# Token tiles of 384 and 512, three early attention units, six staging slots, and one VectorE pass fewer per step of layer 1

### What does this kernel compute?

```python
# q, k, v: (4, 8, 576, 64); chunks of 64 tokens attend only within themselves
scores = q_c @ k_c.T / sqrt(64)
attn = exp(scores - scores.max(-1)); attn = attn / (attn.sum(-1) + 1e-9)
x = (attn @ v_c) as (2304 tokens, 512)
h = x @ w_in;   r = maximum(h, 0);  g = s * (r * r) + b;      x = g @ w_out      # layer 1
h = x @ w2_in;  g = h * tanh(log1p(exp(h)));                  y = g @ w2_out     # layer 2
# w_in, w2_in: (512, 2048); w_out, w2_out: (2048, 512); float32 throughout
```

### What does the change do?

The five tiles become 384, 512, 512, 512 and 384 tokens, and layer 2 takes them in the order 1, 2, 3, 4, 0. Three attention units run ahead of the first tile, and the scores of the fourth too; the first filler falls from 18 matmuls to 9, and the fillers between the units are set anew. Layer 1's weight pieces go through six staging slots, four of them in the part of `acts` that is not yet in use; one piece instead of three is split ahead of the first step, the others one per step, on ScalarE behind the gate and ahead of the attention's work. In layer 1, square and scale become one VectorE instruction, and the bias is added where the high and low parts are made.

```diff
@@ -24,21 +24,21 @@
 PIECES = KF // 2
 SCALE = 1.0 / HEAD_DIM ** 0.5
 EPS = 1e-9
-WARM_UP = 18
-HOLD = 6
+WARM_UP = 9
 LAG1, LAG2 = 2, 3
 
 
-TILES = [(0, 256)] + [(256 + 512 * i, 512) for i in range(4)]
+TILES = [(0, 384)] + [(384 + 512 * i, 512) for i in range(3)] + [(1920, 384)]
 NT = len(TILES)
+LAYER2_ORDER = [1, 2, 3, 4, 0]
 MAXTOK = max(n for _, n in TILES)
-EARLY = 2
+EARLY = 3
 
 W_CAP = float(np.exp(20.0) * (np.exp(20.0) + 2.0))
 
 
 
-VALUES_STEP = dict(zip(range(EARLY, NATT), [3, 6, 10, 13] + [16 * t + f for t in (1, 2, 3) for f in (1, 5, 9, 13)]))
+VALUES_STEP = dict(zip(range(EARLY, NATT), [3, 6, 10, 13] + [16 * t + f for t in (1, 2) for f in (1, 5, 9, 13)] + [49, 55, 61]))
 SCORES_STEP = {k: VALUES_STEP.get(k - 1, 0) for k in VALUES_STEP}
 TRANSPOSE_STEP = {k: SCORES_STEP[k] + 2 for k in VALUES_STEP}
 SCORES_AT = {s: k for k, s in SCORES_STEP.items()}
@@ -50,16 +50,15 @@
 
 
 
-PIECE_ORDER = [("in", 0), ("out", 0), ("in", 1)]
+PIECE_ORDER = [("in", 0)]
 SPLIT_AT = {}
-for _f in range(KF - 2):
-    if _f % 2 == 0 and _f // 2 + 2 < PIECES:
-        SPLIT_AT[0, _f] = len(PIECE_ORDER)
-        PIECE_ORDER.append(("in", _f // 2 + 2))
-    if _f % 2 == 1:
-        SPLIT_AT[0, _f] = len(PIECE_ORDER)
-        PIECE_ORDER.append(("out", _f // 2 + 1))
-SPLIT_BEFORE = 3
+for _f in range(KF - 1):
+    SPLIT_AT[0, _f] = len(PIECE_ORDER)
+    if _f % 2 == 0 and _f // 2 + 1 < PIECES:
+        PIECE_ORDER.append(("in", _f // 2 + 1))
+    else:
+        PIECE_ORDER.append(("out", _f // 2))
+SPLIT_BEFORE = 1
 FIRST_OF_LAYER2 = len(PIECE_ORDER)
 for _f in range(2, KF):
     if _f % 2 == 0:
...
+
+RAW_SLOTS = 6
+RAW_SLOT = [i % RAW_SLOTS if i < FIRST_OF_LAYER2 else i % 2 if i < FIRST_BESIDE_MISH else 1
+            for i in range(len(PIECE_ORDER))]
 RAW_ROUND = [RAW_SLOT[:i + 1].count(RAW_SLOT[i]) for i in range(len(PIECE_ORDER))]
 RAW_BEFORE = [max((j for j in range(i) if RAW_SLOT[j] == RAW_SLOT[i]), default=None)
               for i in range(len(PIECE_ORDER))]
@@ -116,19 +118,24 @@
         att_words = 4 * half
         raw_at = 2 * MAXTOK + att_words
         area = sb("area", [P, raw_at + 2 * raw_words])
-        raw = area[:, raw_at:].rearrange("p (s n) -> p s n", s=2)
+        spare = TOKENS - (RAW_SLOTS - 2) * 2 * P
+        raw = [area[:, raw_at + i * raw_words:raw_at + (i + 1) * raw_words].rearrange("p (d n) -> p d n", d=KD)
+               for i in range(2)]
+        raw += [acts[:, :, spare + i * 2 * P:spare + (i + 1) * 2 * P] for i in range(RAW_SLOTS - 2)]
         hidden = area[:, 0:2 * MAXTOK].rearrange("p (s n) -> p s n", s=2)
-        early = acts[:, :, :].rearrange("p d n -> p (d n)")
-
-        def attention_set(words):
+
...
-                v=words[:, 2 * half:3 * half].rearrange("p (i n) -> p i n", i=BLOCKS),
-
-                probs=words[:, 3 * half:4 * half])
-
-        sets = [attention_set(area[:, 2 * MAXTOK:raw_at]),
-                attention_set(early[:, 0:att_words])]
+                qk=qk.rearrange("p (i n) -> p i n", i=2 * BLOCKS),
+                v=v.rearrange("p (i n) -> p i n", i=BLOCKS),
+
+                probs=probs)
+
+        own = area[:, 2 * MAXTOK:raw_at]
+        sets = [attention_set(own[:, 0:2 * half], own[:, 2 * half:3 * half], own[:, 3 * half:4 * half]),
+                attention_set(acts[:, 0, 0:2 * half], acts[:, 1, 0:half], acts[:, 2, 0:half]),
+                attention_set(acts[:, 3, 0:2 * half], acts[:, 1, half:2 * half], acts[:, 2, half:2 * half])]
+        assert 2 * half <= spare
 
         mish_e = area[:, 0:4 * MAXTOK].rearrange("p (s n) -> p s n", s=4)
         mish_den = area[:, 4 * MAXTOK:6 * MAXTOK].rearrange("p (s n) -> p s n", s=2)
...
 
         def values_of(which):
             return att_banks[which][:, :, 0:256].rearrange("p h (b t) -> p b h t", b=2)
...
@@ -194,12 +200,15 @@
         block = ctx.enter_context(nc.Block())
 
 
+        def tokens_of(T):
+            return T if T < NT else LAYER2_ORDER[T - NT]
+
         def cols_of(T):
-            at, count = TILES[T % NT]
+            at, count = TILES[tokens_of(T)]
             return slice(at, at + count)
 
...
             load_qk(0, 0)
             load_qk(1, 1)
             load_v(0, 0)
+            load_qk(2, 2)
             load_v(1, 1)
             load_piece(0)
+            load_v(2, 2)
+            load_qk(EARLY)
             load_piece(1)
+            load_piece(2)
             sp.dma_start(s_col[:, :], gate_scale).then_inc(cols_loaded, 16)
             sp.dma_start(b_col[:, :], gate_bias).then_inc(cols_loaded, 16)
-            load_qk(EARLY)
+            for i in range(3, RAW_SLOTS):
+                load_piece(i)
             load_v(EARLY)
             for i in range(SPLIT_BEFORE):
                 for j in LOADS_AFTER[i]:
...
                 s = scores_of(which)
                 for i in range(KD):
@@ -369,18 +385,25 @@
 
             pe.wait_ge(warm_zero, 1)
             hold_clock(WARM_UP)
-            for k in range(EARLY):
-                att_scores(k, k)
-                hold_clock(2 if k < EARLY - 1 else HOLD + 3)
+            att_scores(0, 0)
+            hold_clock(2)
+            att_scores(1, 1)
+            hold_clock(2)
+            att_scores(2, 2)
+            hold_clock(12)
             pe.wait_ge(ident_done, 1)
             att_transpose(0, 0)
-            hold_clock(HOLD - 1)
+            hold_clock(3)
             att_values(0, 0)
+            hold_clock(4)
+            att_transpose(1, 1)
+            hold_clock(4)
+            att_values(1, 1)
+            att_transpose(2, 2)
+            hold_clock(3)
+            att_values(2, 2)
+            att_scores(EARLY, 0)
             hold_clock(2)
-            att_transpose(1, 1)
-            hold_clock(HOLD - 1)
-            att_values(1, 1)
-            hold_clock(HOLD)
             for T in range(2 * NT):
                 lag = LAG1 if T < NT else LAG2
                 for f in range(KF):
@@ -388,7 +411,7 @@
                     up(T, f)
                     if step in VALUES_AT:
                         att_values(VALUES_AT[step])
-                    if step in SCORES_AT:
+                    if step > 0 and step in SCORES_AT:
                         att_scores(SCORES_AT[step])
                     if T == NT and f < LAG2:
                         if f < LAG1:
...
@@ -456,7 +480,8 @@
                 if n >= 2:
                     act.wait_ge(down_done, n - 1)
                 w = width(n // KF)
-                nc.scalar.activation(g_hi[:, n % 2, 0:w], hidden[:, n % 2, 0:w], ACT.Copy).then_inc(g_hi_done, 1)
+                nc.scalar.activation(g_hi[:, n % 2, 0:w], hidden[:, n % 2, 0:w], ACT.Identity,
+                                     bias=b_col[:, 0:1]).then_inc(g_hi_done, 1)
 
             def mish_hi(n):
                 act.wait_ge(gate_done, n + 1)
@@ -485,12 +510,14 @@
             att_exp(0, 0)
             att_exp(1, 1)
             att_copy(0, 0)
+            att_exp(2, 2)
+            x_hi_early(0)
             w_hi(0)
-            x_hi_early(0)
             att_copy(1, 1)
             x_hi_early(1)
-            w_hi(1)
-            w_hi(2)
+            att_copy(2, 2)
+            x_hi_early(2)
+            act.wait_ge(cols_loaded, 32)
             for T in range(NT):
                 for f in range(KF):
                     step = KF * T + f
@@ -504,11 +531,13 @@
                     if f == LAG1 - 1 and T > 0:
                         y_out(T - 1, 0)
                         y_out(T - 1, 2)
+                    if T == 0 and (T, f) in SPLIT_AT:
+                        w_hi(SPLIT_AT[T, f])
                     if step in SOFTMAX_AT:
                         att_exp(SOFTMAX_AT[step])
                     if step in TRANSPOSE_AT:
                         att_copy(TRANSPOSE_AT[step])
-                    if (T, f) in SPLIT_AT:
+                    if T > 0 and (T, f) in SPLIT_AT:
                         w_hi(SPLIT_AT[T, f])
             gate_hi(KF * NT - 1)
             exp_step(KF * NT)
...
@@ -603,21 +632,19 @@
                         dve.wait_ge(down_done, KF * (T + 1))
                     nc.vector.tensor_copy(acts[:, d, cols_of(T)], sums[:, d, 0:width(T)]).then_inc(y_dve, 1)
 
-            def square(n):
+
+            def scaled_square(n):
                 h = hidden[:, n % 2, 0:width(n // KF)]
                 dve.wait_ge(relu_done, n + 1)
-                nc.vector.tensor_tensor(h, h, h, ALU.mult).then_inc(square_done, 1)
-
-            def gate(n):
-                h = hidden[:, n % 2, 0:width(n // KF)]
-                dve.wait_ge(square_done, n + 1)
-                nc.vector.tensor_scalar(h, h, s_col[:, 0:1], b_col[:, 0:1], ALU.mult, ALU.add).then_inc(gate_done, 1)
+                nc.vector.scalar_tensor_tensor(out=h, in0=h, scalar=s_col[:, 0:1], in1=h,
+                                               op0=ALU.mult, op1=ALU.mult).then_inc(gate_done, 1)
 
             def gate_lo(n):
                 w = width(n // KF)
                 dve.wait_ge(g_hi_done, n + 1)
```

(68 more changed lines are left out.)

### What does the profiler show before the change?

The page is one execution under the profiler, slowest core; times in us unless marked ns, Lnnn a source line. Parts: engine busy times, 40 slices in busy tenths (PEclk is TensorE's granted clock), DMA queues, the critical chain, the costliest instruction groups (busy, mean ns, idle before and its releaser), DMA issues.

```text
span 849.5 us, 12487 instructions
## 1 busy us (share of the span) xinstructions
PE 836.3 (98%) x5111; PEld 705.1 (83%) x5111; DVE 567.5 (67%) x1005; ACT 347.5 (41%) x617; POOL 0.7 (0%) x6
## 2 busy tenths in 40 slices
PE   8899999999999999999999999999999999999997
PEld 7899888888888888888889988888888888888886
DVE  4987444554436434445568997778777877787775
ACT  3564222322223222333345564446444544455443
POOL 0000000000000000000000000000000000000000
PEclk9999999999999999999999999999999999999999
DMA  5663111111111000003320100000000000001001
GB/s 186 212 226 111 38 39 38 38 38 38 39 38 38 17 22 13 1 25 100 99 75 1 51 25 0 1 1 30 20 1 1 23 27 1 1 0 50 1 1 50
DMA packets 13017, 36.45 MB, mean 43 GB/s; under 512 B 1696, under 2 KB 2208, under 8 KB 12960
## 3 DMA queue, kind: packets, MB, share of 16 engines
q1 hardware_dynamic: 12960, 35.66, 12.3%
HBM read 30.93 MB, written 4.72 MB: 42 GB/s over the span
## 4 chain that ended last, share of the span: by engine, by line
PE 88%; DVE 8%; ACT 2%; DMA 1%; issue 0%; DVEq 0%; ACTq 0%
PE sums L359 14%; PE pre L339 14%; PE pre L341 14%; PE pre L340 14%; PE sums L361 14%; PE sums L360 14%; PE pre L310 1%; PE pre L368 1%; DMA area<-w_out_dram 1%; DVE down_lo L548 1%; PE pre L292 1%; DVE g_lo L625 1%; DVE area L658 1%; DVE area L665 1%; PE pre L284 1%; DVE up_lo L548 1%
## 5 line engine op out<-in xcount | busy, mean ns | idle before, releaser
L359 PE MATMUL sums<-g_hi,down_hi 128*128 128x512 f32 (+1 forms) x640 | 237.8, 372 | 4.5 <-DVE g_lo L619 2.5
L339 PE MATMUL pre<-x_hi,up_hi 128*128 128x512 f32 (+1 forms) x640 | 237.2, 371 | 1.1 <-DVE x_lo L553 0.8
L361 PE MATMUL sums<-g_hi,down_lo 128*128 128x512 f32 (+1 forms) x640 | 235.5, 368 | 0.0
L360 PE MATMUL sums<-g_lo,down_hi 128*128 128x512 f32 (+1 forms) x640 | 235.5, 368 | 0.0
L341 PE MATMUL pre<-x_hi,up_lo 128*128 128x512 f32 (+1 forms) x640 | 235.5, 368 | 0.0
L340 PE MATMUL pre<-x_lo,up_hi 128*128 128x512 f32 (+1 forms) x640 | 235.4, 368 | 0.0
L609 DVE TENSOR_TENSOR area<-area 128x512 f32<-128x512 f32 (+1 forms) x80 | 51.0, 638 | 179.7 <-ACT area L452 179.6
L359 PEld LDWEIGHTS sums<-g_hi,down_hi 128*128 128x128 f32 x640 | 120.6, 188 | 27.0 <-DVE g_lo L625 3.1
L339 PEld LDWEIGHTS pre<-x_hi,up_hi 128*128 128x128 f32 x640 | 120.6, 189 | 21.0 <-issue 1.6
L452 ACT ACTIVATE area<-pre 128x512 f32<-128x512 f32 (+1 forms) x80 | 44.3, 554 | 228.4 <-PE pre L341 228.4
L341 PEld LDWEIGHTS pre<-x_hi,up_lo 128*128 128x128 f32 x640 | 120.7, 189 | 20.2
(11 more groups left out here) (55 smaller groups left out, 582.9 us busy)
## 6 DMA issues: line engine op xcount, KB each, us to landing
area<-qk_dram SPq DMA_DIRECT2D x17, 512.0 KB, 4.2
area<-w_in_dram SPq DMA_DIRECT2D x16, 512.0 KB, 3.5
area<-w_out_dram SPq DMA_DIRECT2D x16, 512.0 KB, 3.6
area<-v_dram SPq DMA_DIRECT2D x17, 256.0 KB, 4.5
out_dram<-acts SPq DMA_DIRECT2D x16, 256.0 KB, 2.5
acts<-qk_dram SPq DMA_DIRECT2D x1, 512.0 KB, 4.6
out_dram<-acts SPq DMA_DIRECT2D x4, 128.0 KB, 1.9
acts<-v_dram SPq DMA_DIRECT2D x1, 256.0 KB, 5.1
```

What stands on the lines that cost most here:

```text
L339: nc.tensor.matmul(y, w_hi, xh, start=d == 0, stop=False)
L359: nc.tensor.matmul(y, w_hi, gh, start=f == 0, stop=False)
L360: nc.tensor.matmul(y, w_hi, gl, start=False, stop=False)
L361: last = nc.tensor.matmul(y, w_lo, gh, start=False, stop=f == KF - 1)
```

### What were the times without the change?

| what | value |
|---|---|
| median of 3 runs | 850.97 us |
| the profiled execution: its own time, its span | 851.34 us, 849.5 us |
| PE, PEld busy | 836.3 us (98%), 705.1 us (83%) |
| DVE, ACT busy | 567.5 us (67%), 347.5 us (41%) |
| share of PE in the chain that ended last | 88% (DVE 8%, ACT 2%, DMA 1%) |
| longest waits of PE: for the softmax of the early units; for g_lo, once | 3.1 us in 4 waits; 2.5 us in 1 |
| mean ns of a matmul of 512, of 256 columns | 389, 283 (ends are modelled, they overlap) |

### Faster or slower?

Faster: a run takes 0.78% less time than it did.

The changed kernel takes 844.33 us (median of 6 runs, 844.15 to 844.56) against 851.01 us for the kernel before (6 runs): a ratio of 0.9922, 95% interval 0.9911 to 0.9932. That is 6.7 us saved. In the profiled executions the span went from 849.5 to 842.4 us.

What follows compares the result with a forecast made beforehand. TensorE was taken to bound the kernel, never idle between 600 and 700 us, so only idle time and filler could fall. The terms summed as 1 + 1.5 + 1 + 1.3 + 2.2 = 7 us, giving 844 us, range 840.5 to 848.5.

Steps and rivals of the forecast that it cites:

- tile pace: All tiles: a 256-column matmul took 115 ns, barely over half of 226 at 512, so new tile sizes alone give about 1 us.
- first tile: Early in layer 1, TensorE idle about 3 us between 24 and 30 us: six slots and one piece per step gain 1.5 us.
- start: Before the first product: scores about 2 us earlier, third unit's softmax adds some 3 us, matmuls leave the loop; net 1 us gained.
- layer 2's narrow tile: Layer 2, 486 to 492 us: TensorE idle 0.8 us, VectorE nearly full; 384 columns give it more time, about 1.3 us.
- tail: Kernel's end: serial chain of 0.70 us passes, last matmuls and a store shrinks by a quarter at 384 columns, 2.2 us.
- the load wait: Between 24 and 30 us, VectorE splits a piece whose load waited for one of two slots (3.47 us); six slots end it.
- the fourth unit's softmax and a weight pass would still hold the first down product: Early on VectorE: these should still delay that product after the load wait ends, so only 1.5 us of about 3 is gained.
- The VectorE pass saved in layer 1 off the path once the first tile is over: Layer 1 after its first tile: the saved pass is off the path; no gain counted in the sum.
- The way to the other side: Softmax chain: nine fillers leave TensorE idle, clock falls to 1.2 GHz, chain exposed; costs 8 us against 7 gained, 852 us.

### Why the total came out right, and which of its terms did not

The total was forecast as 844 us and measured as 844.33 us, against 851.01 us before. The main cause is the tile sizes, with layer 2's order. With the old ones put back alone the changed kernel took 850.19 us against 844.33 us, so 5.9 of the 6.7 us saved hang on them. The tile sizes and the order were not tried apart, and neither was tried alone on the kernel before. They work by giving TensorE more matmul time in each step to cover fixed VectorE work. The forecast expected this in layer 2 and missed it in layer 1.

That the total fits is luck. Its five terms were tile pace 1 us, first tile 1.5, start 1, layer 2's narrow tile 1.3 and tail 2.2. Read by tile from TensorE's timeline, as the time beyond that of undisturbed matmuls, they came out as 0, 2.8, 2.5, 1.9 and 0.1 us, less 0.3 us lost elsewhere: 7.1 us of span. Two terms too large made up for three too small.

- **Tile pace ("the new tile sizes alone are worth about 1 us", since a matmul of 256 columns was read as barely over half of one of 512): wrong, it is nothing.** An undisturbed step takes 2.88, 4.16 and 5.44 us at 256, 384 and 512 columns, so both sets of five tiles make 24.64 us a step. The 115 ns of the forecast came from dividing a stretch of 6 us by the 52 matmuls that touched it; those cut by its edges are counted too. Start to start it is 2.88 us / 24 = 120 ns.
- **The first tile of layer 1, forecast as 1.5 us gained by six slots and one piece per step: the wrong mechanism, and too small for the tiles.** Beyond its matmuls this tile cost 12.91 us in the kernel before, 14.55 us with the old tiles in the changed kernel and 10.08 us with the new ones: the tiles give 4.5 us there, the largest single item. Each of its steps has a weight pass of 1.22 us on VectorE whatever the tile's width, and in most there is a softmax pass or more. In 2.88 us of matmuls that does not always fit, in 4.16 us it does after the first three steps. VectorE was not full even so: behind the first three steps it was busy 86% of the time (41.2 of 47.9 us) with the old tiles and 74% (45.1 of 61.2 us) with the new ones, so it is the passes of single steps that come late. With half of each weight pass left out in the kernel with old tiles (a pass fell from 1.22 to 0.69 us) the kernel took 847.02 against 850.19 us, all but 0.2 us of it in this tile; what makes up the other 1.3 of the 4.5 us was not tried. The slots are worth nothing that could be seen: with two instead of six the changed kernel took 844.55 us. That the load wait would end was right, but with two slots it was gone too; what is left is that one piece instead of three is split ahead and one in each step, which was not tried alone. Right too was that the fourth unit's softmax and a weight pass would still hold the first down product: TensorE waited 1.2 us there.
- **The start, 1 us net (a shorter warm-up, less the third unit's softmax, and that unit's matmuls out of the loop): too small.** The first product starts 0.67 us sooner than before (19.28 against 19.95 us), and the fourth tile has one unit less, 1.78 us. The shorter warm-up is worth 1.7 us in the changed kernel (846.03 us with 18 fillers; the first product 1.42 us later). The third early unit was tried with the old tiles: without it the kernel took 850.99 against 850.19 us. It takes 1.78 us out of the loop and puts the first product off by 1.06 us. About 0.6 of these 0.8 us is clock, since of the executions at a granted clock of 1.00 those with two units took 850.41 us and those with three 850.18 us.
- **Layer 2's narrow tile, 1.3 us for 384 columns instead of 256: too small, and which part of the change gave the gain stays open.** Beyond matmuls that tile and its neighbours cost 2.34 us before and 0.40 us after, 1.9 us. The idle 0.8 us that the forecast read there was one wait, at the tile's end, for VectorE's split of the next tile's 512-column x. Another 1.0 us lies in the two steps that wait behind weight passes. The new order puts both beside a 512-column tile, and the new width gives a step more time; which of the two ended these waits was not tried. In the kernel before:

```profile
490.80 2.50 DVE L553 TENSOR_TENSOR x_lo<-acts,x_hi 128x512 fp32r<-128x512 f32 x4
...
491.64 0.47 PE L339 MATMUL pre<-x_hi,up_hi 128*128 128x512 f32 x1 [0.81 <-DVE x_lo L553]
```

- **The tail, 2.2 us: wrong in size.** The last tile and the stores cost 5.20 us beyond matmuls before and 5.06 us after. The last tile's narrower matmuls save time there, but those columns are done elsewhere, and two of the three last products still wait for passes that shrank only from 0.70 to 0.56 us while the matmuls beside them shrank too. Counting a narrower tail as a gain counts the same columns twice.
- **The VectorE pass saved in layer 1 off the path once the first tile is over: borne out, though not tried alone.** The tiles after the first cost 14.30 and 14.40 us beyond matmuls before and after. What it is worth inside the first tile stays open.
- **The way to the other side, a clock that falls with fewer fillers: the opposite happened, and no term counted it.** It was the kernel before whose clock fell: 0.74 of full speed from 10 to 15 us, where the changed kernel had 1.00. Of 30 more executions of the kernel before, 24 had a mean granted clock below 1.00 (median 851.52 us) and 6 had 1.00 (849.17 us, 848.53 to 849.73). All 6 of the changed kernel had 1.00. So about 2 of the 6.7 us saved are clock; as the dip stands ahead of the first up matmul, they lie within the start. The 5.9 us of the tiles are not touched by this, as both kernels ran at 1.00 (one execution of 11 at 0.999).

One thing more was in no forecast: with the old tiles the rest of the change gains little or loses. At 1.00 the kernel with old tiles and all the rest took 850.18 us, 1.0 us more than the kernel before at 1.00 (849.17 us). A kernel with old tiles and two early units, but with the shorter warm-up, the slots, the order of pieces and the shorter gate, took 850.99 us, a ratio of 0.9996 (0.9987 to 1.0005) to the kernel before. Its first product starts 1.75 us sooner, and its first tile then takes 1.66 us longer, 1.4 us of it in the last step (4.66 against 3.24 us). In the changed kernel an earlier start was kept whole. And a clock below 1.00 made this kernel only 0.8 us slower (851.20 against 850.41 us), against 2.3 us for the kernel before. That the narrow tile swallowed an earlier start fits a first tile whose end VectorE sets, but the order of pieces was changed in it as well, and the shorter warm-up was not tried alone in it.

The fixed part of a VectorE pass can be read from the kernel before: the same product of two operands took 420 ns on 256 columns and 692 ns on 512, so about 148 ns of each does not depend on width. The Trainium skill says so in "VectorE: DVE Perf Modes", section "The TRN2 errata — SBUF-src ops pay a fixed extra latency per instruction": the cost is per instruction, a single large tile pays it once and many small ones each time, and its formula of (N + 151)/0.96 ns for an add of two fp32 operands gives 424 and 691 ns. The trace agrees within 1%.

### What carries over to other kernels?

Where a stage has work of fixed size in each step (here a weight pass of 1.22 us and a softmax), give that stage a wider tile (384 instead of 256 columns here), and compare the engine's work per step with the matmul time per step, not over the kernel. Before crediting a tile size with a gain, take the undisturbed step time of each width, start to start, and subtract it everywhere: what is left by tile says where time can be won, and a shorter tail is no gain if its columns only moved. An off-path saving, such as the four staging slots here, is best settled by undoing it alone. And compare executions at the same granted clock: here about 2 of the 6.7 us came from a dip that most executions of the kernel before had.

### What did the runs show of the hardware?

The time of an fp32r matmul, start to start and each with its own weight load, was 120.0, 173.3 and 226.7 ns at 256, 384 and 512 columns (a step's time over 24) at a granted clock of 1.00, the 2.4 GHz level. Taking the columns at 2.4 GHz off leaves 13.3 ns in all three. The Trainium skill, in "TensorE: Matmul & The Clock Gate", section "Wait — 56ns, not 53.3ns?", has N / 2.4 GHz + about 2.5 ns for back-to-back matmuls at the 2.4 GHz level, 215.7 ns at 512; for these matmuls the trace differs, and the measured 226.7 ns decides.

The granted clock dipped in the kernel before between 10 and 15 us, where TensorE stood idle for 1.98 us waiting for the first softmax, and not in the changed kernel, where the first scores start 2.0 us sooner and fillers run up to the first transposes. Before, then after (length, each engine's busy us, clock, DMA share, GB/s):

```profile
10.00:15.00 5.00, 3.02 (x19) 2.33 (x21) 3.90 (x10) 2.17 (x3) 0.00 (x0) 0.74 0.09 33
```

```profile
10.00:15.00 5.00, 4.67 (x57) 3.78 (x56) 4.66 (x11) 3.15 (x5) 0.00 (x0) 1.00 0.92 324
```

At the lower level of 1.2 GHz the four transposes of the first unit took 0.99 us before, and 0.45 us after in the chains. It is the idle time and not the number of fillers in front that goes with the dip. With nine in front and the first softmax waited for 1.96 us idle (old tiles, two early units) the clock from 10 to 15 us was 0.70, and 7 of 11 executions were below 1.00. With 18 in front and at most 0.26 us of idle time there (the changed kernel with the old warm-up) all 4 executions were at 1.00. The same stretch, first with nine, then with 18:

```profile
10.00:15.00 5.00, 4.50 (x49) 4.06 (x50) 3.15 (x7) 2.29 (x4) 0.00 (x0) 0.70 0.85 271
```

```profile
10.00:15.00 5.00, 4.49 (x54) 3.52 (x53) 4.66 (x11) 2.78 (x5) 0.00 (x0) 1.00 0.80 287
```
